# Transfers of v over all 128 partitions, and another order of the start-up on TensorE

### Which function is being tuned?

```python
# q, k, v: (4, 8, 768, 64); mem_k, mem_v: (4, 8, 8, 64); all float32
chunk, left_ctx, right_ctx = (32, 16, 8)
for c in range(nc):
    ...
    k_full = np.concatenate([mem_k, k_ctx], axis=2)
    v_full = np.concatenate([mem_v, v_ctx], axis=2)
    scores = scale * np.matmul(q_c, k_full.transpose(0, 1, 3, 2))
    scores = scores - np.max(scores, axis=-1, keepdims=True)
    a = np.exp(scores)
    a = a / (np.sum(a, axis=-1, keepdims=True) + 1e-09)
    out[:, :, c_start:c_end] = np.matmul(a, v_full)
x = out.transpose(0, 2, 1, 3).reshape(3072, 512)
h = x @ w_in                      # 512 -> 2048
x = (h * np.cos(h)) @ w_out       # 2048 -> 512
h = np.maximum(np.maximum(x @ w1, x @ w2), x @ w3)   # 512 -> 768
return h @ w_out2                 # 768 -> 512
```

### Which lines change?

Each of the two transfers of a group's v now takes 64 rows of the input and fills all 128 partitions with 512 columns, where it filled 64 partitions with two pieces of 512 columns. The bytes and their places in SBUF are the same. In the start-up of TensorE, the third turn stands ahead of values(1); the filler before it is 512 columns wide in place of 256, and the filler behind it is gone.

```diff
-                for half in range(2):
-                    sp.dma_start(vals_at(n)[head_rows(half), :].rearrange("p (r x) -> p r x", r=2),
-                                 v_in[n, :, :].rearrange("(r p) (o x) -> o p r x", r=2, o=2)[half, :, :, :])\
-                      .then_inc(v_sem(n)[0], 16)
+                for r in range(2):
+                    sp.dma_start(vals_at(n)[:, 512 * r:512 * r + 512],
+                                 v_in[n, head_rows(r), :].rearrange("p (o x) -> o p x", o=2)).then_inc(v_sem(n)[0], 16)
...
             values(0)
             fill(7, 2)
             turn_probs(1)
-            fill(6, 2)
+            fill(6, 4)
+            turn_probs(2)
             values(1)
-            turn_probs(2)
-            fill(7, 2)
             values(2)
             fill(7, 2)
```

### What did one profiled run look like?

One profiled execution on the slowest core, in us unless ns is written; L12 is line 12 of the kernel. 1 busy time (PEld: TensorE's weight loads), 2 busy tenths in 40 slices (PEclk: granted clock), 3 DMA queues, 4 the chain that ended last, 5 costly groups with the idle time before them and its releaser, 6 DMA issues.

```text
span 944.8 us, 21207 instructions
## 1 busy us (share of the span) xinstructions
PE 934.0 (99%) x9008; PEld 915.8 (97%) x9008; DVE 682.5 (72%) x945; ACT 510.0 (54%) x681; POOL 185.3 (20%) x207
## 2 busy tenths in 40 slices
PE   7999999999999999999999999999999999999998
PEld 4999999999999999999999999999999999999998
DVE  4767676686766789899989899757446347678771
ACT  3788797877978984343343345443224224344541
POOL 0021112122121211001000003931000002657720
PEclk9999999999999999999999999999999999999999
DMA  7992556455553443444454343331120201335522
GB/s 247 295 322 109 173 173 223 146 190 183 193 188 123 163 159 121 134 134 157 143 191 136 123 132 102 114 123 57 63 105 34 101 34 56 123 101 202 182 108 78
DMA packets 59166, 135.59 MB, mean 144 GB/s; under 512 B 5568, under 2 KB 15296, under 8 KB 59072
## 3 DMA queue, kind: packets, MB, share of 16 engines
q1 hardware_dynamic: 48704, 98.58, 32.2%
q0 software_dynamic: 10368, 35.66, 10.4%
HBM read 87.03 MB, written 47.19 MB: 142 GB/s over the span
## 4 chain that ended last, share of the span: by engine, by line
PE 89%; DVE 6%; DMA 2%; ACT 1%; issue 1%; SPq 0%; DVEq 0%; ACTq 0%
PE ps L640 28%; PE ps L642 27%; PE ps L641 27%; PE ps L682 3%; DVE units L1245 3%; PE ps L654 2%; PE ps L665 1%; ACT units L947 1%; DVE units L1270 1%; DVE work L1231 1%; DMA work<-v_in 1%; DMA work<-g_dram 0%; DMA work<-qk_in 0%; DVE units L1225 0%; DVE work L1229 0%
## 5 line engine op out<-in xcount | busy, mean ns | idle before, releaser
L640 PE MATMUL ps<-units 128*128 128x384 f32 (+1 forms) x1936 | 603.5, 312 | 1.5 <-DVE units L1245 1.2
L642 PE MATMUL ps<-units 128*128 128x384 f32 (+1 forms) x1936 | 599.8, 310 | 0.0
L641 PE MATMUL ps<-units 128*128 128x384 f32 (+1 forms) x1936 | 599.7, 310 | 0.0
L640 PEld LDWEIGHTS ps<-units 128*128 128x128 f32 x1936 | 367.3, 190 | 4.0 <-DVE units L1245 1.6
L641 PEld LDWEIGHTS ps<-units 128*128 128x128 f32 x1936 | 367.4, 190 | 0.0
L642 PEld LDWEIGHTS ps<-units 128*128 128x128 f32 x1936 | 367.3, 190 | 0.0
L947 ACT CAST units<-work 128x1024 fp32r<-128x1024 f32 x96 | 85.8, 939 | 121.0 <-DVE work L1231 113.8
L1097 ACT COPY work<-ps 128x384 f32<-128x384 f32 (+1 forms) x144 | 63.5, 454 | 146.2 <-PE ps L642 144.9
L1245 DVE TENSOR_TENSOR units<-work,units 128x1024 fp32r<-128x1024 f32 x96 | 101.5, 1099 | 8.7 <-ACT units L947 8.7
L537 POOL DMA_DIRECT2D g_dram<-work x64 | 46.7, 729 | 293.5 <-DVE work L1208 293.5
L1203 DVE SCALAR_TENSOR_TENSOR work<-work 128x768 f32<-128x768 f32 x64 | 61.1, 954 | 41.5 <-ACT work L922 41.5
(11 more groups left out here) (92 smaller groups left out, 772.8 us busy)
## 6 DMA issues: line engine op xcount, KB each, us to landing
g_dram<-work POOLq DMA_DIRECT2D x64, 384.0 KB, 3.8
work<-g_dram SPq DMA_DIRECT2D x48, 512.0 KB, 3.8
work<-qk_in SPq DMA_DIRECT2D x18, 768.0 KB, 6.5
work<-w_in POOLq DMA_DIRECT2D x40, 256.0 KB, 3.5
h_dram<-work SPq DMA_DIRECT2D x24, 384.0 KB, 2.9
work<-h_dram SPq DMA_DIRECT2D x18, 512.0 KB, 4.1
work<-y_dram SPq DMA_DIRECT2D x8, 768.0 KB, 6.2
out<-work SPq DMA_DIRECT2D x22, 256.0 KB, 2.3
```

Source lines behind the costliest of these rows:

```text
L640: pe.matmul(o, wh, mh, start=start, stop=False, skip_group_check=onto)
L641: pe.matmul(o, wh, ml, start=False, stop=False, skip_group_check=onto)
L642: return pe.matmul(o, wl, mh, start=False, stop=stop, skip_group_check=onto)
```

### How fast was the old version?

| | before |
|---|---|
| median of 3 runs | 948.71 us |
| profiled execution, its own time | 946.61 us |
| its span | 944.8 us |
| TensorE matmul busy | 934.0 us (99%) |
| VectorE / ScalarE busy | 682.5 us / 510.0 us |
| mean DMA rate over the span | 144 GB/s |
| mean granted TensorE clock | 0.998 |

### What was predicted before the run?

TensorE was taken to bound the kernel, busy 934.0 of 944.8 us; overlapping start-up savings, less 0 to 1 us for later loads, summed to 0.5 to 2.5 us, likeliest 1.5, giving 947.2 us (944.3 to 949.9).

### What happened to the run time?

The kernel now needs 16.3% more time.

The kernel became slower by a sixth: 1100.61 us (median of 4 runs, 1100.47 to 1103.29) against 947.2 us, ratio 1.1628 with a 95% interval of 1.1585 to 1.1671. The span of the profiled execution went from 944.8 to 1098.7 us, the mean granted clock of TensorE from 0.998 to 0.93.

The account below looks back on a forecast made before the run.

Parts of the forecast that it names:

- If v now comes at the rate of qk, at most 1.1 us goes: Start-up, first values' wait for v: v at qk's 412 GB/s in place of 261 saves at most 1.1 us.
- The later transfers of v end no wait, so their new shape can pay only at the start: After the first 25 us: TensorE never waits for later v transfers, so their new shape saves nothing there.
- The clock: Start-up, clock drop to 0.50 after the 1.93 us pause: a shorter or earlier pause gives back up to 1 us.
- The order of the start-up: Start-up: one 0.59 us filler leaves, the third turn precedes values(1); values(2) opens near 20.5 us, 0.6 us sooner.
- TensorE's gap of 1.93 us: Start-up, inside a filler, no semaphore wait: expected to stay, move early into values(2) and end near 20.5 us.
- The way to the other side: Values(1) behind the longer filler ends 1 us later, delaying loads and then TensorE at scores or weights: about 949.7 us.
- the 0.03 for slower: Whole kernel: chance 0.03 of slower by over 0.5%, against 0.89 within 0.5% and 0.08 faster.

### Why was the prediction wrong?

**The main cause, which it missed.** The new source pattern puts a dimension of 2 outermost, and each transfer of the values (v) was then carried by 2 of the 16 DMA engines, at 51 GB/s where the old shape had moved 261 in the same stretch. That alone took the kernel from 948.13 to 1101.15 us when the transfers were changed without the new order, and the same destination with 16 outermost in the source took 945.98 us; with 4 outermost it took 975.94 us. The Trainium skill, page "DMA: Bandwidth & Descriptors", section "Why a DMA increments its semaphore by 16 and not by 1", says that the slowest dimension longer than 1 on each side decides, and that the number of engines is the largest up to 16 that divides both. By that rule the new shape gets 2 (of 2 and 128), the old one 16 (of 64 and 64). The traces agree for the source's side: with the 48 transfers of v on 16 engines the whole kernel had 5,568 packets under 512 B, with 2 outermost 4,896 and with 4 outermost 4,992, just 48 x 14 and 48 x 12 fewer. That the destination's side counts as well, no run shows; it had 64 or 128 throughout.

**"If v now comes at the rate of qk, at most 1.1 us goes": the step that failed.** The forecast took the number of partitions filled as what sets the rate, since the loads of the queries and keys (qk) fill 128 partitions at 412 GB/s, and did not look at the order of the source's dimensions. v came at 51 GB/s instead, and nothing was saved: the first values waited 8.53 us for it where they had waited 1.22 us. The destination turned out to be worth nothing: with 16 engines under it, the rate from 12.5 to 15 us was 234 GB/s, against 246 with the old transfers in the same order, and both kernels took 945.98 us. What holds v below 412 GB/s in that stretch was not tried.

**"The later transfers of v end no wait, so their new shape can pay only at the start": true for a gain, wrong for a loss.** A load with slack costs nothing until it outlasts the slack. At 5.1 us for each transfer of 256 KB the 48 transfers add up to some 245 us of queue time, in a part of the kernel that ended at about 305 us before, and the same queue also carries qk and the weights there. TensorE then waited 72.7 us for v in ten places, the first of them 8.53 us long in the start-up.

**Waits that the change did not touch on its face.** The scores waited 44.7 us for qk, whose transfers are as before. They are issued on the same sync queue, which was held 5.00 and 4.97 us at single issues behind v, and their loads ran at a DMA share of 1.00, so on all 16 engines, the two busy ones included; their median time from issue to landing went from 7.0 to 14.8 us. One product waited 9.2 us for ScalarE. All these waits come to 126.6 us; with small ones that existed before gone, the idle time of TensorE grew by 121.7 us.

**The clock.** The forecast put at most 1 us on it. Each long wait was followed by a stretch at the lower level: in the start-up the granted clock fell from 1.00 to 0.50 (1.2 of 2.4 GHz) in the wait of 8.53 us for v, and the first values took 2.06 us instead of 1.36. Over the span TensorE was 32.2 us busier with the same work, a fifth of the loss.

**The order of the start-up: right in size, but not shown for the reason given.** The forecast expected 0.5 to 2.5 us from the whole change, with TensorE's gap of 1.93 us carried over to the third group's values, to end near 20.5 us. With the old transfers the new order took 945.98 us against 948.13 us, 2.2 us less (ratio 0.995 to 0.9991), and a gap was there, ending at 20.96 us. But the forecast took it for a pause that waits for nothing: v for the third group landed only at 19.64 us, so 0.85 us of the 2.17 us were a wait for v. Nor do the two traces show the gain. The filler behind the third values starts at 22.48 us with the new order and at 22.38 us before; the scores of the second group had started 1.0 us later in that execution (8.09 against 7.06 us), and whether the order made that up is open. That the size came out right is in part luck; it is lost under 153 us.

**The way to the other side.** The forecast saw it in the second group's values coming 1 us later, 949.7 us in all. The loads of v themselves were not named as a risk, so the range of 944.3 to 949.9 us and the 0.03 for slower were far too sure. The doubt belonged to the rewritten access pattern, not to the order.

### What carries over to other kernels?

Before changing the shape of a transfer, write out both access patterns, as they are issued, with their outermost counts: a rearrangement that gives the same bytes at the same places left two engines in sixteen at work here. The check in a profile is quick: the DMA share of a stretch in which only that load runs (0.13 was two engines), and the count of packets under 512 B against the number of transfers. If the destination must be filled in this way, lay the source out so that a larger dimension stands outermost (16 and 64 gave the full rate here, 4 did not); and a load that ends no wait today is still worth pricing at its new rate against the time that it has.

### What did the runs show of the hardware?

- The same transfer of 256 KB in 2 KB pieces moves 51 GB/s with 2 outermost in its source, some 90 with 4 (with share 0.24 to 0.26), and 234 with 16. Filling 128 partitions in place of 64 made no difference to the time (945.98 us both).
- Transfers that use few engines held up later ones in the same queue: an issue that takes 0.6 us otherwise took 5.00 us, and the next one, for weights with a shape of their own, 4.97 us.
- TensorE has a gap that begins between 18.1 and 18.8 us in the three kernels near 946 us. In the kernel before, it is 1.93 us inside a filler that waits for nothing. With the new order it stands ahead of the third values, 2.17 us with the old transfers and 3.55 us with 16 outermost in the source; there v landed at 19.64 and 19.44 us, and the 1.32 and 2.22 us behind the landing have no releaser in the profile. What makes that part is open.
